# Three small edits to a convolution and gated-MLP kernel: a one-column buffer moved to the end of the declarations, the last tile's output handled by blocks, and the first transposes tied to an earlier convolution step

## The chip, the cores and the metric

The kernel runs on one core of a Trainium2 chip. The metric is the device time of one execution in microseconds (us). Before the change it is 1363.15 us, the median of three runs (1363.05 to 1363.18).

## The reference

Two stages follow each other. The first is a causal convolution over 7 positions whose taps are a softmax over `weight_gen`, one set of taps for each position and each of 8 heads. The second is a gated MLP over 16384 tokens of width 192 with 1536 hidden columns.

```python
def _attn_ref(x, weight_gen):                 # x (4, 4096, 192), weight_gen (4, 4096, 8, 7)
    ...
    w = np.exp(weight_gen - np.max(weight_gen, axis=-1, keepdims=True))
    w = w / (np.sum(w, axis=-1, keepdims=True) + 1e-09)
    ...                                       # x padded with 6 zero rows ahead of each sequence
    out = np.einsum('bshk,bskhg->bshg', w, x_unf)

def _moe_ref(x, w_gate, w_val, w_out):        # (192, 1536), (192, 1536), (1536, 192)
    gate = 1.0 / (1.0 + np.exp(-(x @ w_gate)))
    val = x @ w_val
    return (gate * val @ w_out).astype(np.float32)
```

## The kernel before

Each partition holds 128 consecutive tokens, and the work goes in 32 tiles of 4 tokens for each partition, 512 tokens in all. Two tiles make a pair, and there are 16 pairs. Each engine has its instructions written out by hand: the first pairs and the last ones in full, those between as a hardware loop. Semaphores alone join the engines.

For a tile VectorE (DVE) runs 14 convolution steps, `CONV` in the code, each of which adds one to the semaphore `conv_step`. Seven multiply `x_in` with `taps` into `acc` or `tap_x`, five add into `acc`, step 13 writes `attn_main` (the first 128 of the 192 columns) and step 14 writes `attn_rem` (the other 64). The result must then be transposed. For the first five tiles TensorE (PE) does it in `turn`, where half 0 turns the four blocks of `attn_main` into the PSUM bank `turn_ps`, and half 1 turns `attn_rem`. For the other tiles DVE transposes blocks of 32 and 24 small DMAs (`shuffle`, issued by SyncE's queue) move the blocks.

ScalarE (ACT) casts the turned tile into `a_hi` and `a_rem`, DVE forms the remainders `a_lo` and the other half of `a_rem`. These split operands stand in for a product in full float32.

PE then does for each of 12 chunks `j` of the hidden columns ten matmuls of 512 columns into `up_ps` (five for the gate, five for the value; `up_half`, L761), ACT takes the sigmoid, DVE multiplies (`hid`), ACT and DVE split the product into `h_hi` and `h_lo`, and `down` adds the chunk's share of the output to `y_ps`. `y_ps` has four PSUM banks, one for each block `b` of 128 tokens. In each bank columns 0 to 191 (`0:D`) and 192 to 383 (`D:2D`) hold two partial sums that must be added in the end. `down` runs two matmuls for each block, L791 with 384 columns and L794 with 192.

When a tile is through, ACT copies two banks at a time to `y_parts` (`copy_y`, L401), DVE adds the two partial sums (`add_y`, for the last tile L724), and SyncE's queue stores the tile (for the last tile L343, two DMAs of two blocks each).

At the start PE has nothing to compute until tile 0 is convolved. It waits for convolution steps 6 to 13 of tile 0 in turn, and after each it runs two matmuls of 512 columns on weights that are already there (`warm`, L802), whose result is overwritten. Behind these 16 matmuls stand the four transposes of `attn_main` (L739) and the two of `attn_rem` (L742), and behind them the first matmuls of tile 0, `first_up`.

Of the kernel before, what the change touches and what calls it, by code (L numbers as in the profile page):

```python
# [12 lines left out]
P = 128  # L13


def dynamic_conv_glu_kernel(nc, x, weight_gen, w_gate, w_val, w_out, out):
# [49 lines left out]
    with ExitStack() as ctx:  # L66
        def sb(name, shape, dt):
            return ctx.enter_context(nc.sbuf_tensor(name, shape, dt))

        def sem(name):  # L70
            return ctx.enter_context(nc.semaphore(name))
# [10 lines left out]
        w2_raw = sb("w2_raw", [P, FC, D], F32)  # L82
        w2_parts = sb("w2_parts", [P, FC, 2, D], F32R)

        spark = sb("spark", [P, 1], F32)
        top = sb("top", [P, 2 * TI, H], F32)
        total = sb("total", [P, 2 * TI, H], F32)
        share = sb("share", [P, 2 * TI, H], F32)
# [19 lines left out]
        h_lo = [sb(f"h_lo{i}", [P, N], F32R) for i in range(HB)]  # L108
        y_parts = sb("y_parts", [P, TI, 2, D], F32)
        y = [sb(f"y{i}", [P, TI, D], F32) for i in range(2)]  # L110

        def bank(name):
            return ctx.enter_context(nc.psum_tensor(name, [P, 512], F32))
# [41 lines left out]
        y_half_done = sem("y_half_done")  # L155
        y_copied = sem("y_copied")
        y_done = sem("y_done")
        y_tail_done = sem("y_tail_done")
        stored = [sem(f"stored{i}") for i in range(2)]

# [12 lines left out]
        def static(v):  # L173

            return isinstance(v, int)
# [68 lines left out]
        def _(sp):  # L244
# [94 lines left out]
            for pair in range(PAIRS - 3, PAIRS):  # L339
                pair_steps(pair)  # L340
            for half in range(2):
                sp.wait_ge(y_tail_done, half + 1)
                sp.dma_start(out_rows[:, (SPAN - TI + 2 * half) * D:(SPAN - TI + 2 * half + 2) * D],  # L343
                             y[1][:, 2 * half:2 * half + 2].rearrange("p i d -> p (i d)")).then_inc(stored[1], 16)
            sp.wait_ge(stored[0], 16 * PAIRS)
# [9 lines left out]
        @block.scalar  # L355
        def _(act):
            def exp(pair):

                act.wait_ge(less_top, pair + 1)
                act.activation(expo[:], expo[:], ACT.Exp).then_inc(exp_done, 1)  # L360

            def a_parts_hi(pair, i, half):

                if by_dma(pair, i):
                    n = dma_tile(pair, i)
                    if half == 0:
                        act.wait_ge(main_landed, 16 * MAIN_DMAS * (n + 1))
                        act.copy(a_hi[i][:], turned_main[:]).then_inc(a_hi_done, 1)
                    else:
                        act.wait_ge(rem_landed, 16 * REM_DMAS * (n + 1))  # L370
                        act.copy(a_rem[i][0:REM], turned_rem[:]).then_inc(a_hi_done, APARTS - 1)
                    return
                act.wait_ge(turned, 4 * pair + 2 * i + half + 1)
                bank = turn_bank(pair, i, half)
                if half == 0:
                    act.copy(a_hi[i][:], bank[:]).then_inc(a_hi_done, 1)  # L376
                else:
                    for low in range(2):
                        rows = slice(low * REM, (low + 1) * REM)
                        act.copy(swapped(a_rem[i][rows, :], low),  # L380
                                 bank[rows, 0:N // 2].rearrange("p (m n) -> p m n", m=2)).then_inc(a_hi_done, 1)

            def sigmoid(s, k):

                act.wait_ge(gate_done, s + 1)
                act.activation(sig[k % 2][:], gate_ps(k)[:], ACT.Sigmoid).then_inc(sig_done, 1)  # L386

            def hidden_hi(s, k):
                act.wait_ge(hid_done, s + 1)
                wait(act, y_part_done, s - HB + 1)  # L390
                act.copy(h_hi[k % HB][:], hid[k % 2][:]).then_inc(h_hi_done, 1)  # L391

            def copy_y(pair, i, half):

                t = 2 * pair + i
                if half == 0:
                    act.wait_ge(y_half_done, t + 1)
                    wait(act, y_done, t)
                else:
                    act.wait_ge(y_part_done, FC * (t + 1))  # L400
                act.copy(y_parts[:, 2 * half:2 * half + 2].rearrange("p i a d -> p i (a d)"),  # L401
                         y_ps[:, 2 * half:2 * half + 2, 0:2 * D]).then_inc(y_copied, 1)

            def w1_parts_hi(q):
                cols = slice(2 * q * P, (2 * q + 2) * P)
                act.wait_ge(w1_loaded[[low <= 2 * q < past for low, past in GROUPS].index(True)], 96)
                act.copy(w1_hi[:, :, :, cols], w1_raw[:, :, :, cols]).then_inc(w1_hi_done, 1)

            act.wait_ge(spark_set, 1)
            act.activation(spark[:], spark[:], ACT.Exp)  # L410
            act.wait_ge(halo_zero, 1)
            for b in range(2, P // PER_BATCH):
                halo_of_batch(act, 0, b)
            halo_of_ends(act, 0)
            exp(0)
            w1_parts_hi(0)
            w1_parts_hi(1)
            act.wait_ge(w2_loaded, 16)
            act.copy(w2_parts[:, :, 0], w2_raw[:]).then_inc(w2_hi_done, 1)
            for half in range(2):  # L420
                a_parts_hi(0, 0, half)
            for s in range(2):
                sigmoid(s, s)
                hidden_hi(s, s)
                w1_parts_hi(2 + s)

            def tiles(pair, last):


                first = isinstance(pair, int) and pair == 0  # L430
                for k in range(2, 2 * FC + 2):
                    s = 2 * FC * pair + k
                    there = k < 2 * FC or not last
                    if there:
                        sigmoid(s, k)
                    if first and k % FC == FC - 1:
                        a_parts_hi((k + 1) // (2 * FC), (k + 1) // FC % 2, 1)
                    exp_at = {0: EXP_AT_FIRST, 1: EXP_AT_SECOND}[pair] if static(pair) and pair < 2 else EXP_AT
                    if k == exp_at and not last:
                        exp(pair + 1)  # L440
                    if k % FC == 1:
                        copy_y(pair, k // FC - 1, 0)
                    if there:
                        hidden_hi(s, k)
                    if k % FC == 1:
                        copy_y(pair, k // FC - 1, 1)
                    if first and k in (3, 5):
                        w1_parts_hi(4 + (k - 3) // 2)
                    for half in range(1 if first else 2):
                        if k == turn_at(pair, half):  # L450
                            a_parts_hi(pair, 1, half)
                        elif k == FC + turn_at(pair, half) and not last:
                            a_parts_hi(pair + 1, 0, half)

            tiles(0, False)
            tiles(1, False)
            with nc.Fori(2, PAIRS - 1, engines=[act.engine], hint_back_edge=True) as pair:
                tiles(pair, False)
            tiles(PAIRS - 1, True)

        @block.vector
        def _(dve):
# [255 lines left out]
            tiles(PAIRS - 2, False)  # L718
            tiles(PAIRS - 1, True)
            dve.wait_ge(stored[1], 16 * (PAIRS - 1))  # L720
            for half in range(2):
                blocks = slice(2 * half, 2 * half + 2)
                dve.wait_ge(y_copied, 2 * (TILES - 1) + half + 1)
                dve.tensor_tensor(y[1][:, blocks], y_parts[:, blocks, 0], y_parts[:, blocks, 1], ALU.add)\  # L724
                    .then_inc(y_tail_done, 1)

        @block.tensor
        def _(pe):
            def turn(pair, i, half):


                t = 2 * pair + i
                pe.wait_ge(conv_step, CONV * (t + 1))
                bank = turn_bank(pair, i, half)
                if bank is turn_ps:
                    wait(pe, a_lo_done, APARTS * t + half)
                if half == 0:
                    for b in range(TI):
                        mm = pe.transpose(bank[:, b * P:(b + 1) * P], attn_main[:, b], ident[:])  # L739
                else:  # L740
                    for m in range(TI // 2):
                        mm = pe.transpose(bank[:, m * P:(m + 1) * P],  # L742
                                          attn_rem[:, 2 * m:2 * m + 2].rearrange("p i d -> p (i d)"), ident[:])
                mm.then_inc(turned, 1)
# [37 lines left out]
            def down(pair, k):  # L782
# [4 lines left out]
                for b in range(TI):  # L787
                    if j == 0 and b % 2 == 0:
# [4 lines left out]
                              start=(j == 0), stop=False, skip_group_check=True)  # L793
                    mm = pe.matmul(y_ps[:, b, 0:D], h_lo[k % HB][:, cols], w2_parts[:, j, 0],  # L794
                                   start=False, stop=(j == FC - 1), skip_group_check=True)
                    if j == FC - 1 and b == 1:
                        mm.then_inc(y_half_done, 1)
                mm.then_inc(y_part_done, 1)

            def warm():  # L800

# [1 line left out]
                          start=True, stop=True, skip_group_check=True)  # L803

            pe.wait_ge(w1_hi_done, 1)
            for n in range(CONV - 8, CONV):
                pe.wait_ge(conv_step, n)
                for _ in range(2):
                    warm()
# [59 lines left out]
```

## Time and profile before

| | |
|---|---|
| median of the runs | 1363.15 us |
| the profiled execution's own time | 1362.98 us |
| its span, first to last instruction | 1361.2 us |
| busy: PE, PE weight loads, DVE, ACT | 1342.8, 1167.2, 1025.1, 600.3 us |
| first real matmul (L761) starts | 20.99 us |
| last matmul starts | 1356.77 us |
| last output DMA is issued | 1358.61 us |

The span is what the trace holds. The execution's own time is 1.8 us longer, which lies around the span. A matmul's row starts where the array takes it up and ends when its result has come through, so rows of neighbouring matmuls overlap, and the spacing of their starts tells the rate. PEld is the weight load of a matmul, which runs beside the matmul ahead of it.

### The profile page before, as it was taken

The numbers are of one execution on the slowest core, as the hardware profiler recorded it, in microseconds if no ns is written. First come the engines' busy times: TensorE is split into PE (matmuls) and PEld (weight loads), VectorE is DVE, ScalarE is ACT, GpSimd is POOL, SyncE is SP. The second block draws the span as 40 slices with busy tenths as digits, with TensorE's granted clock in tenths as the row PEclk, the third lists the DMA queues.
The fourth block names the chain that finished last, engine by engine and source line by source line (L and its number), as shares of the span: only waits on it lengthen the run. The fifth ranks groups of instructions, "written<-read, shape, count | busy, mean of one in ns | idle before, by whom it ended". The sixth has DMA issues, their size and how long they took to land.

```text
span 1361.2 us, 20097 instructions
## 1 busy us (share of the span) xinstructions
PE 1342.8 (99%) x6958; PEld 1167.2 (86%) x6958; DVE 1025.1 (75%) x1479; ACT 600.3 (44%) x957; POOL 0.7 (0%) x6
## 2 busy tenths in 40 slices
PE   6999999999999999999999999999999999999998
PEld 4888888888888888888888888888888888888887
DVE  8887877777777778777787777787777777777743
ACT  4544444444543445444354443544444454344443
POOL 0000000000000000000000000000000000000000
PEclk9999999999999999999999999999999999999999
DMA  7110111201112111121011111111120111101000
GB/s 227 37 41 20 41 37 53 59 20 47 55 40 59 23 46 53 40 59 52 20 53 49 47 52 23 53 47 47 52 58 21 46 56 40 52 22 46 20 13 24
DMA packets 109361, 63.00 MB, mean 46 GB/s; under 512 B 95136, under 2 KB 100124, under 8 KB 109336
## 3 DMA queue, kind: packets, MB, share of 16 engines
q1 hardware_dynamic: 109238, 62.38, 16.1%
q10 hardware_dynamic: 98, 0.30, 0.1%
q8 instruction: 14, 0.23, 0.1%
q14 instruction: 11, 0.09, 0.0%
HBM read 39.43 MB, written 12.58 MB: 38 GB/s over the span
## 4 chain that ended last, share of the span: by engine, by line
PE 96%; SPq 1%; DVE 1%; issue 1%; DMA 0%; ACT 0%; ACTq 0%; DVEq 0%
PE up_ps L761 65%; PE y_ps L791 21%; PE y_ps L794 10%; SPq L298 1%; PE y_ps L802 0%; DMA x_in<-in_x_dram 0%; SPq L304 0%; DVE tap_x L218 0%; ACT sig L386 0%; DMA turned_rem<-flip_rem 0%; DVE acc L223 0%; DVE hid L553 0%; DVE x_in L563 0%; DVE h_lo L557 0%; PE turn_ps L739 0%
## 5 line engine op out<-in xcount | busy, mean ns | idle before, releaser
L553 DVE TENSOR_TENSOR hid<-up_ps,sig 128x512 f32<-128x512 f32 x384 | 265.6, 692 | 269.0 <-PE up_ps L761 114.8
L791 PE MATMUL y_ps<-w_parts,h_hi 128*128 128x384 f32 x1536 | 460.0, 354 | 0.0
L391 ACT CAST h_hi<-hid 128x512 fp32r<-128x512 f32 x384 | 237.9, 620 | 444.3 <-DVE hid L553 430.1
L794 PE MATMUL y_ps<-w_parts,h_lo 128*128 128x192 f32 x1536 | 384.8, 251 | 0.0
L386 ACT ACTIVATE sig<-up_ps 128x512 f32<-128x512 f32 x384 | 230.4, 600 | 258.5 <-PE up_ps L761 258.1
L761 PE MATMUL up_ps<-a_hi,w_hi 128*128 128x512 f32 x768 | 310.8, 405 | 0.9 <-ACT a_hi L376 0.5
L794 PEld LDWEIGHTS y_ps<-w_parts,h_lo 128*128 128x128 f32 x1536 | 292.5, 190 | 14.7
L761 PE MATMUL up_ps<-a_lo,w_hi 128*128 128x512 f32 x768 | 303.5, 395 | 0.0
L761 PE MATMUL up_ps<-a_rem,w_hi 128*128 128x512 f32 x768 | 303.5, 395 | 0.0
L761 PE MATMUL up_ps<-a_hi,w_lo 128*128 128x512 f32 x768 | 303.4, 395 | 0.0
L791 PEld LDWEIGHTS y_ps<-w_parts,h_hi 128*128 128x128 f32 x1536 | 288.4, 188 | 16.6 <-DVE h_lo L557 0.2
L557 DVE TENSOR_TENSOR h_lo<-hid,h_hi 128x512 fp32r<-128x512 f32 x384 | 264.2, 688 | 48.8 <-ACT h_hi L391 45.5
L761 PE MATMUL up_ps<-a_rem,w_lo 128*128 128x512 f32 x768 | 300.5, 391 | 0.0
L218 DVE TENSOR_TENSOR tap_x<-x_in,taps 128x768 f32<-128x768 f32 x192 | 182.3, 950 | 0.0
L761 PEld LDWEIGHTS up_ps<-a_rem,w_lo 128*128 128x128 f32 x768 | 144.0, 188 | 35.8
L761 PEld LDWEIGHTS up_ps<-a_rem,w_hi 128*128 128x128 f32 x768 | 143.6, 187 | 35.9 <-DVE a_rem L544 0.3
L761 PEld LDWEIGHTS up_ps<-a_lo,w_hi 128*128 128x128 f32 x768 | 143.9, 187 | 32.8
L761 PEld LDWEIGHTS up_ps<-a_hi,w_hi 128*128 128x128 f32 x768 | 144.2, 188 | 19.5 <-DVE w_lo L568 0.8
L761 PEld LDWEIGHTS up_ps<-a_hi,w_lo 128*128 128x128 f32 x768 | 145.4, 189 | 16.8
L223 DVE TENSOR_TENSOR acc<-acc,tap_x 128x768 f32<-128x768 f32 x160 | 151.8, 949 | 0.0
L401 ACT COPY y_parts<-y_ps 128x768 f32<-128x768 f32 x64 | 51.2, 802 | 35.2 <-PE y_ps L794 35.2
L218 DVE TENSOR_TENSOR acc<-x_in,taps 128x768 f32<-128x768 f32 x32 | 30.4, 949 | 0.2 <-DMA x_in<-in_x_dram 0.2
(47 smaller groups left out, 322.5 us busy)
## 6 DMA issues: line engine op xcount, KB each, us to landing
x_in<-in_x_dram SPq DMA_DIRECT2D x30, 960.0 KB
out_dram<-y SPq DMA_DIRECT2D x31, 384.0 KB, 2.3
turned_main<-flip_main SPq DMA_DIRECT2D x432, 16.0 KB, 1.8
gen<-in_weight_gen_dram SPq DMA_DIRECT2D x16, 224.0 KB, 4.6
turned_rem<-flip_rem SPq DMA_DIRECT2D x216, 16.0 KB, 1.8
w_raw<-in_moe_w_out_dram SPq DMA_DIRECT2D x1, 1152.0 KB, 6.4
w_raw<-in_moe_w_gate_dram SPq DMA_DIRECT2D x6, 128.0 KB, 6.5
w_raw<-in_moe_w_val_dram SPq DMA_DIRECT2D x6, 128.0 KB, 6.6
```

The source lines that it names most:

```text
L218: return eng.tensor_tensor(dst[:, rows].rearrange("p i (h g) -> p i h g", h=H), heads[:, rows], weights[:, rows].unsqueeze(3).to_broadcast ...
L223: return eng.tensor_tensor(dst[:, rows], acc[:, rows, cols], tap[:, rows, cols], ALU.add)
L298: sp.dma_start(turned_main[c * BLK:(c + 1) * BLK].rearrange("p (b q j) -> p b q j", b=TI, j=BLK)[:, :, q], flip_main[q * BLK:(q + 1) * BLK ...
L386: act.activation(sig[k % 2][:], gate_ps(k)[:], ACT.Sigmoid).then_inc(sig_done, 1)
L391: act.copy(h_hi[k % HB][:], hid[k % 2][:]).then_inc(h_hi_done, 1)
L401: act.copy(y_parts[:, 2 * half:2 * half + 2].rearrange("p i a d -> p i (a d)"), y_ps[:, 2 * half:2 * half + 2, 0:2 * D]).then_inc(y_copied, 1)
L553: dve.tensor_tensor(hid[k % 2][:], val_ps(k)[:], sig[k % 2][:], ALU.mult).then_inc(hid_done, 1)
L557: dve.tensor_tensor(h_lo[k % HB][:], hid[k % 2][:], h_hi[k % HB][:].bitcast(F32), ALU.subtract).then_inc(h_lo_done, 1)
L761: mm = pe.matmul(ps[:], w, a[:], start=(n == 0), stop=(n == 4))
L791: pe.matmul(y_ps[:, b, 0:2 * D], h_hi[k % HB][:, cols], w2_parts[:, j].rearrange("p a d -> p (a d)"), start=(j == 0), stop=False, skip_gro ...
L794: mm = pe.matmul(y_ps[:, b, 0:D], h_lo[k % HB][:, cols], w2_parts[:, j, 0], start=False, stop=(j == FC - 1), skip_group_check=True)
```

## The change

1. `spark`, a buffer of one float for each partition, is declared behind all others in place of ahead of `top`. The allocator gives each buffer a start at a multiple of 32 bytes, so the built program has `top` and everything declared after it (all of `taps`, `acc`, `attn_*`, `flip_*`, `turned_*`, `a_*`, `sig`, `hid`, `h_*`, `y_parts`, `y`) 32 bytes lower: `top` starts at byte 137344 in place of 137376. The buffers ahead of it, `x_in` and all weights among them, stay.
2. For the last tile of the last pair ACT no longer copies two banks whole, twice. It copies for each block only columns `D:2D`, as soon as that block's last matmul is through, and DVE adds this copy to columns `0:D`, which it reads from PSUM. The two stores wait for two blocks each.
3. `turn` for half 0 waits for step 13 of the convolution in place of step 14, and the two warm matmuls that waited for step 13 are gone.

```diff
-        spark = sb("spark", [P, 1], F32)
         top = sb("top", [P, 2 * TI, H], F32)
...
         y = [sb(f"y{i}", [P, TI, D], F32) for i in range(2)]
+
+        spark = sb("spark", [P, 1], F32)
...
             for half in range(2):
-                sp.wait_ge(y_tail_done, half + 1)
+                sp.wait_ge(y_tail_done, 2 * (half + 1))
...
+            def copy_last_y(b):
+
+                act.wait_ge(y_block_done, b + 1)
+                wait(act, y_done, TILES - 1)
+                act.copy(y_parts[:, b, 1], y_ps[:, b, D:2 * D]).then_inc(y_block_copied, 1)
...
-                    if k % FC == 1:
+                    if k % FC == 1 and there:
                         copy_y(pair, k // FC - 1, 0)
...
-                    if k % FC == 1:
+                    if k % FC == 1 and there:
                         copy_y(pair, k // FC - 1, 1)
...
             tiles(PAIRS - 1, True)
+            for b in range(TI):
+                copy_last_y(b)
...
-            for half in range(2):
-                blocks = slice(2 * half, 2 * half + 2)
-                dve.wait_ge(y_copied, 2 * (TILES - 1) + half + 1)
-                dve.tensor_tensor(y[1][:, blocks], y_parts[:, blocks, 0], y_parts[:, blocks, 1], ALU.add)\
-                    .then_inc(y_tail_done, 1)
+            for b in range(TI):
+                dve.wait_ge(y_block_copied, b + 1)
+                dve.tensor_tensor(y[1][:, b], y_ps[:, b, 0:D], y_parts[:, b, 1], ALU.add).then_inc(y_tail_done, 1)
...
-                pe.wait_ge(conv_step, CONV * (t + 1))
+                pe.wait_ge(conv_step, CONV * (t + 1) - 1 + half)
...
-                    if j == FC - 1 and b == 1:
+                    if static(pair) and pair == PAIRS - 1 and k == 2 * FC - 1:
+                        mm.then_inc(y_block_done, 1)
+                    elif j == FC - 1 and b == 1:
                         mm.then_inc(y_half_done, 1)
-                mm.then_inc(y_part_done, 1)
+                    elif b == TI - 1:
+                        mm.then_inc(y_part_done, 1)
...
             pe.wait_ge(w1_hi_done, 1)
-            for n in range(CONV - 8, CONV):
+            for n in range(CONV - 8, CONV - 1):
                 pe.wait_ge(conv_step, n)
                 for _ in range(2):
                     warm()
```

Line numbers differ between the two programs by up to 12, since lines were added. The first place is PE's program from its last warm matmuls to the first real ones, before:

```order
13 L802 MATMUL y_ps<-w_hi 128x512 [waits conv_step]
14 L802 MATMUL y_ps<-w_hi 128x512
15 L802 MATMUL y_ps<-w_hi 128x512 [waits conv_step]
16 L802 MATMUL y_ps<-w_hi 128x512
17 L739 MATMUL turn_ps<-ident,attn_main 128x128 [waits conv_step,ident_done]
18 L739 MATMUL turn_ps<-ident,attn_main 128x128 x3
19 L742 MATMUL up_ps<-ident,attn_rem 128x128 [waits conv_step]
20 L742 MATMUL up_ps<-ident,attn_rem 128x128
21 L761 MATMUL up_ps<-a_hi,w_hi 128x512 [waits a_hi_done,w1_lo_done]
```

The same place in the changed program:

```order
13 L814 MATMUL y_ps<-w_hi 128x512 [waits conv_step]
14 L814 MATMUL y_ps<-w_hi 128x512
15 L748 MATMUL turn_ps<-ident,attn_main 128x128 [waits conv_step,ident_done]
16 L748 MATMUL turn_ps<-ident,attn_main 128x128 x3
17 L751 MATMUL up_ps<-ident,attn_rem 128x128 [waits conv_step]
18 L751 MATMUL up_ps<-ident,attn_rem 128x128
19 L770 MATMUL up_ps<-a_hi,w_hi 128x512 [waits a_hi_done,w1_lo_done]
```

Two matmuls are gone, the transposes have moved up behind the 14th warm matmul, and nothing else changed places there.

The second place is the end of ACT's and of DVE's programs, before (290 and 291 are ACT's, 532 and 533 DVE's):

```order
288 L386 ACTIVATE sig<-up_ps 128x512 [waits gate_done]
289 L391 CAST h_hi<-hid 128x512 [waits y_part_done,hid_done]
290 L401 COPY y_parts<-y_ps 128x768 [waits y_done,y_half_done]
291 L401 COPY y_parts<-y_ps 128x768 [waits y_part_done]
...
531 L557 TENSOR_TENSOR h_lo<-hid,h_hi 128x512 [waits h_hi_done]
532 L724 TENSOR_TENSOR y<-y_parts 128x384 [waits y_copied,stored1]
533 L724 TENSOR_TENSOR y<-y_parts 128x384 [waits y_copied]
```

The same place in the changed program:

```order
288 L389 ACTIVATE sig<-up_ps 128x512 [waits gate_done]
289 L394 CAST h_hi<-hid 128x512 [waits y_part_done,hid_done]
290 L411 COPY y_parts<-y_ps 128x192 [waits y_done,y_block_done] x4
...
531 L568 TENSOR_TENSOR h_lo<-hid,h_hi 128x512 [waits h_hi_done]
532 L734 TENSOR_TENSOR y<-y_ps,y_parts 128x192 [waits y_block_copied,stored1]
533 L734 TENSOR_TENSOR y<-y_ps,y_parts 128x192 [waits y_block_copied] x3
```

Two copies of 768 columns became four of 192, and two additions of 384 columns became four of 192 that read one operand from PSUM. All rows between these two places are the same in both programs on every engine, apart from line numbers.

## Rows read from the trace of the kernel before

**Rows 1.** The page, part 1: busy us, share, instructions by engine

```profile
PE 1342.8 (99%) x6958; PEld 1167.2 (86%) x6958; DVE 1025.1 (75%) x1479; ACT 600.3 (44%) x957; POOL 0.7 (0%) x6
```

**Rows 2.** The page, part 4: the chain that ended last, by engine

```profile
PE 96%; SPq 1%; DVE 1%; issue 1%; DMA 0%; ACT 0%; ACTq 0%; DVEq 0%
```

**Rows 3.** Busy time by stretch: us, engines with counts, clock, DMA, GB/s

```profile
21.00:1357.00 1336.00, 1335.36 (x6936) 1162.37 (x6936) 1006.46 (x1453) 592.35 (x949) 0.00 (x0) 1.00 0.15 43
```

**Rows 4.** Timeline: start, length, engine, line; what came before transposes and `first_up`

```profile
18.14 0.69 DVE L223 TENSOR_TENSOR attn_main<-acc,tap_x 128x512 f32<-128x512 f32 x1
18.89 0.47 PEld L802 LDWEIGHTS y_ps<-w_hi 128*128 128x128 f32 x2 [0.22 <-DVE attn_main L223]
19.09 1.22 DVE L568 TENSOR_TENSOR w_lo<-w_raw,w_hi 128x1024 fp32r<-128x1024 f32 x1
19.62 0.60 PE L739 MATMUL turn_ps<-ident,attn_main 128*128 128x128 f32 x4
20.26 0.58 ACT L376 CAST a_hi<-turn_ps 128x512 fp32r<-128x512 f32 x1 [1.42 <-PE turn_ps L739]
20.99 0.47 PE L761 MATMUL up_ps<-a_hi,w_hi 128*128 128x512 f32 x1 [0.55 <-ACT a_hi L376]
```

**Rows 5.** Timeline of PE: all 16 warm matmuls, then the last two alone

```profile
13.04 6.74 PE L802 MATMUL y_ps<-w_hi 128*128 128x512 f32 x16 [13.04 <-DVE acc L223]
...
19.16 0.39 PE L802 MATMUL y_ps<-w_hi 128*128 128x512 f32 x1
19.39 0.39 PE L802 MATMUL y_ps<-w_hi 128*128 128x512 f32 x1
```

**Rows 6.** Timeline of the last tile's end, engine by engine

```profile
1356.77 0.25 PE L794 MATMUL y_ps<-w_parts,h_lo 128*128 128x192 f32 x1
...
1356.49 0.80 ACT L401 COPY y_parts<-y_ps 128x768 f32<-128x768 f32 x1 [1.63 <-PE y_ps L794]
1357.18 0.80 ACT L401 COPY y_parts<-y_ps 128x768 f32<-128x768 f32 x1
...
1357.39 0.56 DVE L724 TENSOR_TENSOR y<-y_parts 128x384 f32<-128x384 f32 x1 [1.81 <-ACT y_parts L401]
1358.02 0.56 DVE L724 TENSOR_TENSOR y<-y_parts 128x384 f32<-128x384 f32 x1
...
1357.97 0.34 SPq L343 DMA_DIRECT2D out_dram<-y  x1
1358.61 0.56 SPq L343 DMA_DIRECT2D out_dram<-y  x1
...
DMA to landing us min/median/max: 2.1/2.2/2.2
```

**Rows 7.** Groups by line and shape: busy us, mean ns of one, idle before

```profile
L223 DVE TENSOR_TENSOR attn_main<-acc,tap_x 128x512 f32<-128x512 f32 x32 | 21.8, 682 | 0.0
L223 DVE TENSOR_TENSOR attn_rem<-acc,tap_x 128x256 f32<-128x256 f32 x32 | 13.4, 418 | 0.0
L568 DVE TENSOR_TENSOR w_lo<-w_raw,w_hi 128x1024 fp32r<-128x1024 f32 x6 | 7.3, 1217 | 0.0
L380 ACT CAST a_rem<-turn_ps 64x256 fp32r<-64x256 f32 x8 | 2.9, 366 | 0.1
L376 ACT CAST a_hi<-turn_ps 128x512 fp32r<-128x512 f32 x5 | 2.9, 580 | 1.4 <-PE turn_ps L739 1.4
```

**Rows 8.** Timeline of PE, early `up_ps` matmuls behind a wait

```profile
22.86 0.39 PE L761 MATMUL up_ps<-a_rem,w_lo 128*128 128x512 f32 x1
23.09 0.39 PE L761 MATMUL up_ps<-a_rem,w_hi 128*128 128x512 f32 x1
```

**Rows 9.** Timeline, pair 14: a late shuffle on SyncE's queue, and PE behind it

```profile
1218.89 7.70 SPq L304 DMA_DIRECT2D turned_rem<-flip_rem  x8
...
1228.79 0.25 PE L794 MATMUL y_ps<-w_parts,h_lo 128*128 128x192 f32 x1
1229.35 0.50 PE L761 MATMUL up_ps<-a_hi,w_hi 128*128 128x512 f32 x1 [0.32 <-DVE a_rem L531]
```

More of the change, by code:

```diff
@@ L157, in dynamic_conv_glu_kernel @@
         y_done = sem("y_done")
+        y_block_done = sem("y_block_done")
+        y_block_copied = sem("y_block_copied")
         y_tail_done = sem("y_tail_done")
```

## The prediction, made before the change was run

> **What bounds the kernel now.** I read the page's busy shares first, then its chain of work, then busy time by stretch, then the timeline at the two ends. PE is busy for 99% of the span, the next engine for 75% [rows 1]. The chain that ended last is 96% PE [rows 2]. By stretch, PE is busy for 1335.36 of the 1336.00 us between 21 and 1357 us [rows 3]. So that stretch is one long row of matmuls, and an edit can shorten it only if a matmul itself gets cheaper or if one of its few waits goes. What is left is the head, 20.99 us until the first real matmul [rows 4], and the tail from the last matmul (1356.77 + 0.25 = 1357.02) to the end of the span at 1361.2 us [rows 6]. The edits of the warm matmuls and of the last tile lie in exactly these two. Everything behind the first real matmul is a chain through PE, so a head that is shorter by some amount moves all of it, and the whole tail, sooner by that amount.
>
> **The head: two warm matmuls out, the transposes sooner.** The chain here is: `attn_main` is written, PE turns it, ACT casts `a_hi`, PE starts. `attn_main` is through at 18.14 + 0.69 = 18.83, and the next PE row, the weight load of the 15th warm matmul, starts at 18.89 [rows 4]. The 16 warm matmuls start at 13.04, the last two of them at 19.16 and 19.39, and the first transpose at 19.62 [rows 4, 5]. So the first 14 took (19.16 − 13.04) / 14 = 0.44 us each for 512 columns, 1.2 columns a nanosecond, which is TensorE's lower level of 1.2 GHz; the last two took 0.23 each, the level of 2.4 GHz. At the lower level two warm matmuls last 0.87 us, as long as one step of the convolution, so PE worked them off late and without a pause. The 15th and 16th are what stood between the end of the 14th at 19.16 and the first transpose at 19.62.
>
> With those two gone the transpose has its input at 18.83 and may load weights at 18.89, but the array is taken by the 14th until 19.16. So the gain isn't the 0.51 us between the two weight loads but 19.62 − 19.16 = 0.46 us; I take 0.45. Half 1 needs step 14, which starts behind step 13 and takes 418 ns for 256 columns [rows 7], so it is through by 19.3 at the latest, while the four transposes hold PE from 19.17 to 19.6: no wait appears. From there each thing follows: `a_hi` is cast at 19.81 in place of 20.26, and the first real matmul could start at 20.54 in place of 20.99. It also waits for `w1_lo`, whose DVE instruction runs from 19.09 to 20.31 whatever the transposes do [rows 4]. That is 0.23 us ahead of 20.54, so it isn't the new bound; it would become one if the head gained 0.65 us. DVE's `a_lo` waits for the same instruction and then for `a_hi`, and moves by the same 0.45. Bounds: 0 below (if something I don't see holds `first_up`), 0.6 above (the clock rises earlier than in this execution, and the 14th ends sooner).
>
> **The tail: the last tile by blocks.** Before, the last matmul of block 3 is through at 1357.02; ACT's first copy holds the engine, so the second starts at 1357.18 and ends at 1357.98; DVE adds from 1358.02 to 1358.58; the DMA is issued at 1358.61 [rows 6]. After, three durations are new.
> - ACT copies 192 columns from PSUM. 256 columns took 366 ns and 512 took 580 [rows 7], 0.84 ns a column, so 192 take 312 ns.
> - DVE adds 192 columns. 256 took 418 and 512 took 682 [rows 7], 1.03 a column, so 352 ns. That one operand lies in PSUM is not new to DVE here: I add nothing.
> - The lag from an engine's end to the next one's start is 0.04 (1357.98 to 1358.02) to 0.11 us (1357.29 to 1357.39) [rows 6].
>
> For block 3: ACT starts at 1357.02 + 0.04 = 1357.06 and ends at 1357.37. Blocks follow each other at PE's pace of 0.29 us (the row of 1356.49 is ACT's start behind block 1, block 3 is 0.57 later), and a copy of 768 columns kept ACT from the next for 0.69 (1356.49 to 1357.18), so one of 192 keeps it for well under 0.29 and no copy queues. DVE, whose additions of 0.35 us overlap a little as rows of one engine do here, starts at 1357.41 to 1357.48 and ends at 1357.76 to 1357.83. The DMA goes out 0.03 later, at 1357.79 to 1357.86, if SyncE's queue is free. The first half's DMA goes out at about 1357.27 and takes 0.34 to 0.6 us of that queue, so it may hold the second until 1357.87. Against 1358.61 the gain is 0.74 to 0.82 us. Both DMAs are of the same size as before and land in 2.1 to 2.2 us [rows 6]; the slower of them takes 0.1 back. I take 0.75. Bounds: 0.55, with the longest lag and the slower landing; 0.82 above. A loss has no place here: ACT and DVE have no other work at that time.
>
> **The buffers 32 bytes lower.** I take 0. The tests in the trace are operations whose tiles all stayed, against those whose tiles all moved. DVE: L568 reads and writes only weights, which stay, 1217 ns for 1024 columns; `attn_main` and `attn_rem` lie behind `spark`, 682 for 512 and 418 for 256 [rows 7]. From 256 to 512 a column costs 1.03 ns, from 512 to 1024 it costs 1.04. One line goes through both kinds, so nothing in DVE is paid for where they lie. PE: the warm matmuls stream `w1_hi`, which stays, and their rows are 0.39 us long and 0.23 apart once the clock is up [rows 5]; the early `up_ps` matmuls stream `a_rem`, which moves, and behind a wait of their own they are 0.39 long and 0.23 apart as well [rows 8]. If the move made DVE or ACT faster it would still lie under PE's 99%. If it made PE faster or slower, 3840 matmuls of `up` would each count: 1 ns is 3.8 us. That is why this edit, and no other, has cases far from my number; the equal rows leave them little room.
>
> The Trainium skill's Vector Engine (DVE) Microarchitecture Reference, section 5.2 on measured stream behaviour, says that streams whose pairs of words start on an odd word cost 1.30 ns a column in place of 1.054. By it a one-word buffer could be costing DVE a fifth of its speed. The trace disagrees that it does here, at 1.03 ns a column behind `spark`. By the row the sum gets nothing, and by that rule it would get nothing either, since DVE is not what PE waits for.
>
> **Sum.** 0.45 + 0.75 = 1.20 us. The profiled execution took 1362.98 us around its span of 1361.2, so it would come to 1361.78. The median of the runs is 0.17 above it, 1363.15, and I predict that less 1.20: 1361.95 us, or 0.09% less. A change of 0.2%, 2.7 us, is about what a measurement of this kernel can tell from none, and this is less than half of that.
>
> **Rivals.**
> 1. *The clock rises later, and the change costs time.* In this execution the level had risen by 19.16, behind six us of warm matmuls without a gap [rows 5]. In the changed kernel PE's work ahead of that is the same, but two matmuls fewer follow, and six short transposes come in their place, then a pause of 0.7 us. If the chip needs more than it got by 19.16, the first real matmuls run at 0.43 in place of 0.23 us each, and a stretch of L us at the lower level loses about 0.46 L. If it takes as long again as the warm matmuls took, 6 us, it loses 2.8, and with the gains of 1.2 the time is 1364.8 us. It decides for slower by over 0.2% from L = (2.7 + 1.2)/0.46 = 8.5 us. Against it speaks that the rows show the level up at 19.16, before the removed matmuls ran, and that it stayed up through the same pause before. Chance 0.05, half of it beyond 0.2%.
>  The Trainium skill's TensorE: Matmul & The Clock Gate, part 4 on PE-mode transpose, says that a transpose "doesn't count as PE-busy the same way". By it the changed kernel has less of what raises the clock. The trace has the level up before the first transpose, so this execution doesn't show which holds.
> 2. *Only one end pays.* The head's gain alone gives 1362.7, the tail's alone 1362.4. For the head this happens if `a_hi` isn't what held `first_up`: the row of 20.99 names it with 0.55 us of waiting [rows 4]. For the tail, if the landing takes up what the issue gained. Chance 0.12.
> 3. *A stall in the long stretch goes, or a new one comes, because times and places moved.* In pair 14 SyncE's queue needed 7.70 us for eight issues, PE got `a_rem` late, and the first matmul of a tile started 0.56 us behind the one ahead in place of some 0.09 [rows 9]. Without it the sum is 1361.5; a second one of the kind gives 1362.4. A transfer from lower addresses might also land sooner, with the same result. Chance 0.10.
> 4. *The 32 bytes speed up or slow down the matmuls.* At 1 ns each the time is 1358.1 or 1365.8. Chance 0.03.
>
> **How the numbers follow.** The sum as it stands has 0.70, rival 1 has 0.05, rival 2 has 0.12, rival 3 has 0.10, rival 4 has 0.03. The likeliest case spans 1361.95 ± 0.3 by the bounds of its two terms. To hold 8 in 10 the range takes in the lone gains and the vanished stall, and some scatter of the runs, which is 0.2 us: 1361.2 to 1363.1. Faster by over 0.2%: 0.02, from rival 4. Slower by over 0.2%: 0.03, from rivals 1 and 4. Within it: 0.95.
>
> **What the changed profile would show.** Head: 14 warm matmuls, the first transpose at about 19.17 and the first real matmul at about 20.54, with the wait still on `a_hi` and not on `w1_lo`. If the first transpose starts at 18.9 the warm matmuls were not late any more; if its spacing is 0.2 in place of 0.11 us, the clock was low. Middle: PE busy for all but 1 us, from first to last real matmul the same 1336 us, DVE and ACT groups with the same mean duration. Tail: four copies of about 0.31 us at PE's pace, the last addition ending about 0.8 us behind the last matmul's end, the second DMA issued about 0.8 us behind it, where it was 1.59. The prediction is wrong if the middle changes by more than 1 us, for which I have no mechanism but rivals 3 and 4.

## The result, and the profile after

The changed kernel takes 1354.33 us (median of four runs, 1354.05 to 1354.81) against 1363.16 (1363.05 to 1363.59): a ratio of 0.9935, 95% interval 0.9918 to 0.9952. It is 8.8 us faster where I had forecast 1.2 and a range that ended at 1361.2. The interval lies below 0.998 as a whole, so the change is clear of the 0.2% that I had taken as the mark. The profiled execution took 1354.81 us, with a span of 1353.0.

The page's parts 1 and 4, which answer to [rows 1, 2]:

```profile
PE 1334.4 (99%) x6956; PEld 1163.3 (86%) x6956; DVE 1025.4 (76%) x1481; ACT 599.9 (44%) x959; POOL 0.7 (0%) x6
...
PE 95%; SPq 2%; DVE 1%; issue 1%; DMA 1%; ACT 0%; ACTq 0%; DVEq 0%
```

PE still bounds the kernel with 99%, but it is busy for 8.4 us less with only two matmuls fewer. Busy time by stretch says where, the middle as in [rows 3]:

```profile
21.00:1349.00 1328.00, 1326.76 (x6933) 1158.45 (x6934) 1006.90 (x1453) 592.00 (x949) 0.00 (x0) 1.00 0.15 43
```

The long stretch is 8 us shorter for the same matmuls. From the first real matmul to the start of the last one it was 1356.77 − 20.99 = 1335.78 us; the timelines below give 1349.45 − 21.11 = 1328.34. The same 1000 us of both kernels, first of the kernel before:

```profile
200.00:1200.00 1000.00, 1000.00 (x5192) 871.53 (x5191) 764.51 (x1106) 444.72 (x710) 0.00 (x0) 1.00 0.16 45
```

and of the changed kernel:

```profile
200.00:1200.00 1000.00, 1000.00 (x5224) 873.94 (x5223) 769.04 (x1113) 449.37 (x716) 0.00 (x0) 1.00 0.16 45
```

PE is busy throughout in both, at the granted clock of 1.00, and starts 5224 matmuls where it started 5192. The chain of work shows it chunk by chunk; these are the ten `up` matmuls of three chunks each, before:

```profile
702.11 2.34 PE up_ps L761 x10
...
705.57 2.34 PE up_ps L761 x10
...
709.04 2.34 PE up_ps L761 x10
```

and after:

```profile
701.43 2.33 PE up_ps L770 x10
...
704.87 2.33 PE up_ps L770 x10
...
708.32 2.33 PE up_ps L770 x10
```

I call the time from a chunk's first `up` matmul to the next chunk's the **period**. Two periods took 6.93 us and now take 6.89. Averaged between 195 and 1190 us it was 3466.7 ns and is 3446.7, to 1 ns the same in every chunk there, whatever DVE does in it. 20.0 ns times 384 chunks is 7.7 us. Of the 20.0 ns the ten `up` matmuls gave 9.2 and the eight of `down` 10.8.

The head, start of `first_up` (L770) and what leads to it, to be held against [rows 4, 5]:

```profile
8.13 0.96 DVE L221 TENSOR_TENSOR acc<-x_in,taps 128x768 f32<-128x768 f32 x1 [0.69 <-DMA x_in<-in_x_dram]
...
13.58 6.33 PE L814 MATMUL y_ps<-w_hi 128*128 128x512 f32 x14 [13.58 <-DVE acc L226]
19.72 0.62 PE L748 MATMUL turn_ps<-ident,attn_main 128*128 128x128 f32 x4
...
21.11 0.47 PE L770 MATMUL up_ps<-a_hi,w_hi 128*128 128x512 f32 x1 [0.55 <-ACT a_hi L379]
```

The same first convolution step of the kernel before:

```profile
7.60 0.96 DVE L218 TENSOR_TENSOR acc<-x_in,taps 128x768 f32<-128x768 f32 x1 [0.21 <-DMA x_in<-in_x_dram]
```

In this execution `x_in` landed 0.53 us later. From that step to the first real matmul it is 12.98 us, where it was 13.39: the edit gained 0.41, and the late landing hid it. The 14 warm matmuls took (19.72 − 13.58) / 14 = 0.44 us each, the lower level of the clock to the last, where the 15th and 16th before had the higher one. The tail, to be held against [rows 6]:

```profile
1349.45 0.25 PE L803 MATMUL y_ps<-w_parts,h_lo 128*128 128x192 f32 x1
...
1349.74 0.32 ACT L411 COPY y_parts<-y_ps 128x192 f32<-128x192 f32 x1
...
1350.11 0.35 DVE L734 TENSOR_TENSOR y<-y_ps,y_parts 128x192 f32<-128x192 f32 x1
...
1350.49 0.48 SPq L346 DMA_DIRECT2D out_dram<-y  x1
...
DMA to landing us min/median/max: 2.0/2.0/2.1
```

From the last matmul's start to the second DMA it is 1.04 us, where it was 1.84; to the end of the span 3.52 in place of 4.39. So of 8.2 us of span 7.4 come from the middle and 0.87 from the tail, and the head gave nothing in this execution.

### The profile page after: what moved, and what is told of

It is laid out like the page before. It is cut to its first block, busy times and chain, and to the rows that moved or that the text cites. A ratio compares the mean times of both kernels' runs of the same rounds, so it can differ in the third digit from the quotient of the medians.

```text
span 1353.0 us, 20100 instructions
## 1 busy us (share of the span) xinstructions
PE 1334.4 (99%) x6956; PEld 1163.3 (86%) x6956; DVE 1025.4 (76%) x1481; ACT 599.9 (44%) x959; POOL 0.7 (0%) x6
## 4 chain that ended last, share of the span: by engine, by line
PE 95%; SPq 2%; DVE 1%; issue 1%; DMA 1%; ACT 0%; ACTq 0%; DVEq 0%
PE up_ps L770 64%; PE y_ps L800 21%; PE y_ps L803 10%; SPq L301 1%; SPq L307 1%; PE y_ps L814 0%; DMA x_in<-in_x_dram 0%; DMA turned_rem<-flip_rem 0%; DVE tap_x L221 0%; ACT sig L389 0%; DVE hid L564 0%; DVE acc L226 0%; DVE flip_main L528 0%; DVE x_in L574 0%; DVE a_rem L542 0%
## 5 line engine op out<-in xcount | busy, mean ns | idle before, releaser
L770 PE MATMUL up_ps<-a_hi,w_hi 128*128 128x512 f32 x768 | 310.2, 404 | 1.4 <-DVE a_rem L542 0.8
L770 PE MATMUL up_ps<-a_rem,w_hi 128*128 128x512 f32 x768 | 304.1, 396 | 0.0
L770 PE MATMUL up_ps<-a_hi,w_lo 128*128 128x512 f32 x768 | 302.3, 394 | 0.0
L770 PE MATMUL up_ps<-a_lo,w_hi 128*128 128x512 f32 x768 | 301.6, 393 | 0.0
L770 PE MATMUL up_ps<-a_rem,w_lo 128*128 128x512 f32 x768 | 299.5, 390 | 0.0
L770 PEld LDWEIGHTS up_ps<-a_rem,w_hi 128*128 128x128 f32 x768 | 143.9, 187 | 34.5 <-DVE a_rem L555 0.3
L770 PEld LDWEIGHTS up_ps<-a_rem,w_lo 128*128 128x128 f32 x768 | 144.3, 188 | 33.6
L770 PEld LDWEIGHTS up_ps<-a_lo,w_hi 128*128 128x128 f32 x768 | 144.3, 188 | 32.2
L770 PEld LDWEIGHTS up_ps<-a_hi,w_hi 128*128 128x128 f32 x768 | 143.9, 187 | 20.0 <-DVE a_rem L542 1.3
L770 PEld LDWEIGHTS up_ps<-a_hi,w_lo 128*128 128x128 f32 x768 | 145.4, 189 | 14.6
```

Source lines behind the costliest of these rows:

```text
L770: mm = pe.matmul(ps[:], w, a[:], start=(n == 0), stop=(n == 4))
```

## The experiments

**Layout or order of work.** The first two kernels take the change apart. Theory A: it is where the tiles lie; my expectations take it as a price for an operand that starts 32 bytes past a multiple of 64. Theory B: PE fell into another rhythm because it was started differently.

```diff
 e1: the kernel before
-        spark = sb("spark", [P, 1], F32)      # ahead of top
+        spark = sb("spark", [P, 1], F32)      # behind y
 e2: the changed kernel
-        spark = sb("spark", [P, 1], F32)      # behind y
+        spark = sb("spark", [P, 1], F32)      # ahead of top
```

> The kernel before with only the one-column buffer moved to the end, so that all tiles behind the weights lie 32 bytes lower, at multiples of 64. Theory A (a matmul costs more where the moving or the stationary operand starts 32 bytes past a multiple of 64): the steady period of one hidden chunk falls from 3466.7 to 3446.7 ns as in the changed kernel, and the time is about 1363.15 - 7.7 = 1355.5 us. Theory B (the period is a rhythm that PE falls into at the start, set by the two matmuls less and the earlier transposes): the period stays 3466.7 and the time 1363.2.

> The changed kernel with the one-column buffer back ahead of the others: only the edits at the head and at the tail. Theory A: period 3466.7 ns, time 1363.15 - 1.2 = 1361.95 us, the sum of the prediction. Theory B: period 3446.7 and a time of about 1354.3.

Measured: e1 1355.18 us, period 3446.7, ratio 0.9927 (0.99 to 0.9953). e2 1361.64 us, period 3466.7, ratio 0.9989 (0.9975 to 1.0004). Theory B falls: the period goes with the buffer, at either way of starting. Busy time by stretch of e1, then of e2:

```profile
200.00:1200.00 1000.00, 1000.00 (x5224) 873.96 (x5223) 769.01 (x1113) 449.54 (x716) 0.00 (x0) 1.00 0.16 45
```

```profile
200.00:1200.00 1000.00, 1000.00 (x5195) 871.57 (x5194) 764.18 (x1106) 445.46 (x710) 0.00 (x0) 1.00 0.16 45
```

Head and tail alone are 1.5 us, less than that ratio's interval can tell from none; the rows at both ends are what shows them. The three edits don't add up exactly: 8.0 and 1.5 us apart, 8.8 together. In the profiled executions `x_in` came later for the changed kernel than for any of the three others, and its stall in pairs 14 and 15 was longer; what the rest is stays open.

**Start or distance.** All of these are the kernel before or e1 with a few bytes declared in between.

```diff
 e3: the kernel before (tiles 64 bytes above those of e1)
         spark = sb("spark", [P, 1], F32)
+        pad = sb("pad", [P, 8], F32)
 e4: the kernel before, e5: e1
+        pad = sb("pad", [P, 8], F32)
         w1_raw = sb("w1_raw", [P, 2, 2, F], F32)
 e8: e1 (32 elements, 128 bytes), e11: e1 (64 elements, 256 bytes)
+        pad = sb("pad", [P, 32], F32)
         top = sb("top", [P, 2 * TI, H], F32)
```

> The kernel before with 32 bytes more ahead of the tiles, so that they lie 64 bytes above those of the changed kernel, again at a multiple of 64 but not of 128. Theory A: period 3446.7 ns, about 1355.5 us. Theory A2 (a multiple of 128 is what counts): some period above 3446.7, 3466.7 if it is all or nothing. Theory C (a distance between the addresses of tiles and weights that are read at the same time, not the start of one): cannot be told, some third period.

> The kernel before with 32 bytes more ahead of the weights: the weights now lie 32 bytes past a multiple of 64, the other tiles at a multiple of 64. In up the stationary operand is off and the moving one is not; in down it is the other way round. Theory A with both operands counting alike: about 3466.7 ns, 1363 us. Theory A with only the moving operand: the ten matmuls of up go back to what they are in the changed kernel and the eight of down get slower. Theory C (the distance of the two operands modulo 64 counts): the same as before, 3466.7.

> The kernel with only the one-column buffer moved, and 32 bytes ahead of the weights: weights and tiles both lie 32 bytes past a multiple of 64, and their distance is what it is in the changed kernel. Theory A (each operand's own start counts, mod 64): worse than with one of them off, a period of 3487 ns or more and some 1367 us or more. Theory C (only the distance of the stationary and the moving operand counts, mod 64 or 128): 3446.7 ns and about 1355.2 us, as with the one-column buffer moved alone.

> The one-column buffer moved, and 128 bytes ahead of the tiles, so that all tiles lie 128 bytes higher against the weights. A rule modulo 64 or 128 gives the changed kernel's period again, 3446.7 ns and 1355.2 us. If the distance counts beyond 128 (0 gave 3446.7, 64 gave 3440.0), another period, and the way it moves says whether more distance keeps helping.

> The one-column buffer moved, and all tiles 256 bytes higher against the weights. If the pattern repeats every 256 bytes: the changed kernel's period, 3446.7 ns, about 1355.2 us. If not, a new period, and more than 256 bytes of the address count.

Measured: e3 1352.82 us, e4 1367.01, e5 1355.23, e8 1365.04, e11 1355.28. e5 decides against theory A: weights and tiles both lie 32 bytes past a multiple of 64, and period and all 18 spacings are those of e1, to the array's cycle. What counts is a distance to the weights, and in the long stretch PE alone reads the weights, so it is one between PE's own operands. e5's row for the same 1000 us:

```profile
200.00:1200.00 1000.00, 1000.00 (x5225) 874.01 (x5224) 768.85 (x1114) 448.97 (x715) 0.00 (x0) 1.00 0.16 45
```

The rows of e8, of e11 and of e4:

```profile
200.00:1200.00 1000.00, 1000.00 (x5184) 875.12 (x5183) 762.98 (x1104) 444.00 (x708) 0.00 (x0) 1.00 0.16 45
...
200.00:1200.00 1000.00, 1000.00 (x5223) 873.97 (x5223) 769.49 (x1113) 449.51 (x715) 0.00 (x0) 1.00 0.16 45
...
200.00:1200.00 1000.00, 1000.00 (x5173) 869.42 (x5172) 760.83 (x1103) 443.38 (x707) 0.00 (x0) 1.00 0.16 45
```

e8 is no repeat of e1, so a rule modulo 64 or 128 falls too. e11 gives e1's spacings again to the cycle, so the distance counts modulo 256 bytes as far as 0 and 256 show it. The chunks bear that out in steps of 512: from one to the next the slice of `w1` moves by 512 bytes and that of `w2_parts` by 1536, and the period stays. e4 has the distance of the kernel before, 32, with weights and tiles both moved. In its profile 49 chunks have 3466.7 ns and 319 have 3480.0; I had expected 3466.7 and 1363 us. The kernel before knows both as well: in its profile tile 1 ran at 3480 and all others at 3466.7. At this distance the executions fall into two groups, 1362.9 to 1363.5 and 1366.9 to 1368.3 us for e4, and the kernel before has both too (1362.6 to 1363.7, 1366.4 to 1367.6), and so has e2, all at a granted clock of 1.00; 13.3 ns times some 320 chunks is the 4.2 us between them. The four executions of the kernel before that stand in the result are all of the lower group. What decides between the groups is not known.

**Which operands.** `up` loads weights from `w1` and streams `a_*`; `down` loads `h_*` as its stationary operand and streams `w2_parts`.

```diff
 e6: e1 (8 elements), e12 (16), e15 (24)
+        pad = sb("pad", [P, 8], F32)
         h_hi = [sb(f"h_hi{i}", [P, N], F32R) for i in range(HB)]
 e7: e1
+        pad = sb("pad", [P, 8], F32)
         a_hi = [sb(f"a_hi{i}", [P, N], F32R) for i in range(2)]
...
+        pad2 = sb("pad2", [P, 24], F32)
         sig = [sb(f"sig{i}", [P, N], F32) for i in range(2)]
 e10: e1 with h_hi and h_lo declared ahead of this
+        pad = sb("pad", [P, 8], F32)
         a_hi = [sb(f"a_hi{i}", [P, N], F32R) for i in range(2)]
 e14: e1 (w1 and a at 32, w2 at 256, h at 288)
+        pad = sb("pad", [P, 8], F32)
         w1_raw = sb("w1_raw", [P, 2, 2, F], F32)
...
+        pad2 = sb("pad2", [P, 56], F32)
         w2_raw = sb("w2_raw", [P, FC, D], F32)
...
+        pad3 = sb("pad3", [P, 8], F32)
         top = sb("top", [P, 2 * TI, H], F32)
```

> The one-column buffer moved, and 32 bytes ahead of h_hi: only the stationary operand of down (h_hi, h_lo) is off by 32 bytes, the operands of up are as in the changed kernel. The eight matmuls of down take 1112.5 ns there and 1123.3 in the kernel before. If the price is paid operand by operand: up stays 2334, down goes to about 1123, the period to 3457, the time to about 1359. If it is a rhythm of the whole chunk: some other split, and up changes although its operands did not.

> The other half: the moving operand of up (a_hi, a_lo, a_rem) is off by 32 bytes, the tiles of down lie 128 bytes higher than in the changed kernel and so again at a multiple of 64. If the price is paid operand by operand: up goes from 2334 to about 2343 ns, down stays at 1112.5, the period is 3456 and the time about 1359. If it is a rhythm of the whole chunk: another split.

> The missing corner of the square: a_hi, a_lo and a_rem 32 bytes past a multiple of 64, h_hi and h_lo at a multiple of 256 from the weights. For this h is declared ahead of a, so the tiles also lie 10 to 12 KiB away from where they were, which should not matter if only the address within some hundred bytes counts. If each group had a price of its own, a to 32 costs what it costs with h at 32 (3433.3 to 3466.7, 33 ns), and the period is 3480 ns and the time about 1368. If it is a rhythm of the whole chunk the corner lies anywhere.

> Tiles of up as in the changed kernel, h_hi and h_lo 64 bytes higher. With h at 0 the period is 3446.7, with 32 it is 3433.3, with everything at 64 it is 3440.0. If more distance of h keeps helping, below 3433 and a time below 1350.7; if 32 is special, above it.

> Tiles of up at distance 0, h at 96. The periods at h 0, 32, 64 are 3446.7, 3433.3, 3426.7. If they fall on towards more distance: 3420 ns, about 1345.5 us. If 64 is the best: above 3426.7.

> Which distance counts. Here w1 and the tiles of up are both moved by 32 bytes, w2 stays (modulo 256) and h is 32 bytes past it. Within up the distance of weights and moving tile is 0, within down it is 32, both as in the layout that gave 3433.3 ns (h at 32, 1350.73 us); only the two transitions between up and down have other distances than there. If the operand that PE loads for the next matmul against the operand that the present one streams is what counts: within up and down the same spacings as in that layout, and 3433.3 ns but for the two transitions, at most some 7 ns off, 1350 to 1353 us. If some other distance counts, such as that of a to h or to w2: far from it, by the values seen so far 3447 to 3487 ns.

All layouts, by the distance modulo 256 bytes of `a` from `w1` and of `h` from `w2`; `up` and `down` are the ns from the first `up` matmul to the first of `down`, and from there to the next chunk:

| a, h | period ns | up | down | kernel: us |
|---|---|---|---|---|
| 0, 0 | 3446.7 | 2334 | 1113 | e1 1355.18, e5 1355.23, e11 1355.28 |
| 32, 32 | 3466.7 or 3480.0 | 2343 or 2352 | 1123 or 1128 | before 1363.16, e4 1367.01 |
| 64, 64 | 3440.0 | 2324 | 1116 | e3 1352.82 |
| 128, 128 | 3473.3 | 2339 | 1134 | e8 1365.04 |
| 32, 0 | 3466.7 | 2352 | 1115 | e10 1362.71 |
| 32, 128 | 3486.7 | 2358 | 1129 | e7 1370.24 |
| 0, 32 | 3433.3 | 2311 | 1123 | e6 1350.73 |
| 0, 32 (e14) | 3433.3 | 2308 | 1125 | e14 1350.33 |
| 0, 64 | 3426.7 | 2302 | 1125 | e12 1347.93 |
| 0, 96 | 3440.0 | 2303 | 1137 | e15 1352.87 |

My expectation of a price for each operand missed in e6, e7 and e10: moving `h` alone made `up` 23 ns faster, whose operands had not moved, and moving `a` costs 20 ns with `h` at 0 and 33 with `h` at 32. e7 was also not the test of `a` alone that I meant it to be, since it puts `h` at 128, which e8 shows to be another place than 0. So no price for each operand by itself adds up, and the chunk goes as one rhythm. With `a` at 0, the best of the four places tried for `h` is 64 (e12); at 96 (e15) the period is longer again. e14 has the period that e6 has. Four `up` matmuls in the middle of a chunk, e6:

```profile
702.97 0.39 PE L762 MATMUL up_ps<-a_rem,w_lo 128*128 128x512 f32 x1
703.20 0.39 PE L762 MATMUL up_ps<-a_hi,w_hi 128*128 128x512 f32 x1
703.42 0.39 PE L762 MATMUL up_ps<-a_hi,w_lo 128*128 128x512 f32 x1
703.65 0.39 PE L762 MATMUL up_ps<-a_lo,w_hi 128*128 128x512 f32 x1
```

and e14:

```profile
703.02 0.39 PE L764 MATMUL up_ps<-a_rem,w_lo 128*128 128x512 f32 x1
703.24 0.39 PE L764 MATMUL up_ps<-a_hi,w_hi 128*128 128x512 f32 x1
703.47 0.39 PE L764 MATMUL up_ps<-a_hi,w_lo 128*128 128x512 f32 x1
703.70 0.39 PE L764 MATMUL up_ps<-a_lo,w_hi 128*128 128x512 f32 x1
```

Both step by 0.227 us, where these three steps take 0.231 to 0.235 in the kernel before, and the periods are equal, though every distance but those within `up` and within `down` differs. So the distance between the stationary and the streamed operand, within `up` and within `down`, is what sets these spacings. Next to where `up` and `down` meet the spacings do differ: the first of `up` is 252.5 ns in e6 and 258.3 in e14, the last 235.0 and 226.7, the first of `down` 175.0 and 178.3, and with smaller ones beside them the differences cancel. Each matmul's own two operands lie to each other there as before. What differs is the distance between operands of neighbouring matmuls, such as the stationary one that PE loads for the next matmul and the one that it streams in the present. That speaks for this pair, but within `up` and `down` no run tells it from a matmul's own pair, so it is argued and not shown.

**The best layout with all edits.** e9 is the changed kernel with e6's pad, e13 with e12's.

> The changed kernel, all its edits, with 32 bytes ahead of h_hi as in the fastest layout so far. If layout on one side and head and tail on the other add up: the period is 3433.3 ns as there, and the time is that layout's 1350.73 less the 1.5 us that the head and tail edits alone gave (1363.17 to 1361.64), 1349.2 us.

> The changed kernel, all its edits, with 64 bytes ahead of h_hi. If layout and the head and tail edits add up: period 3426.7 ns and 1347.93 - 1.5 = 1346.4 us.

Measured: e9 1349.28 us, 0.9885 of before (0.9866 to 0.9903); e13 1346.84 us, 0.9869 (0.9848 to 0.9891), period 3426.7. Both beat the changed kernel, and here layout and the other edits add up to within 0.5 us.

## Why the prediction was wrong, step by step

- *PE bounds the kernel, and the middle is one row of matmuls*: right, and it is why 1.1 ns for each matmul (20.0 / 18) became 7.7 us.
- *The head, 0.45*: right. 0.41 from the first convolution step on; e13 has 12.78 us there where e12 has 13.23. The limit behind it I had misplaced: I set the end of `w_lo` (20.31) against the start of `first_up` (20.54), 0.23 us, where it must be set against the end of `a_hi`'s cast (19.81 + 0.58 = 20.39), 0.08 us. In e2 it is reached. `w_lo` ends there at 18.93 + 1.22 = 20.15, `a_hi` at 20.13, and the row of `first_up` names `w_lo`:

```profile
18.92 0.60 PE L748 MATMUL turn_ps<-ident,attn_main 128*128 128x128 f32 x4
18.93 1.22 DVE L579 TENSOR_TENSOR w_lo<-w_raw,w_hi 128x1024 fp32r<-128x1024 f32 x1
...
19.55 0.58 ACT L379 CAST a_hi<-turn_ps 128x512 fp32r<-128x512 f32 x1 [0.53 <-PE turn_ps L748]
...
20.28 0.47 PE L770 MATMUL up_ps<-a_hi,w_hi 128*128 128x512 f32 x1 [0.55 <-DVE w_lo L579]
```

- *The tail, 0.75*: right in size. The copy took 319 ns for an expected 312, the addition 350 for 352; the issue came 0.80 sooner behind the last matmul's start, and the landing 0.1 faster, 0.87 in all. That is past my upper bound of 0.82. From the last matmul's start to the end of the span e12 takes 4.30 us and e13 3.67, which is 0.63, so the ends scatter by more than the 0.05 that the bound missed by.
- *The buffers 32 bytes lower, "I take 0"*: this step failed, and it alone put the time outside the range. It measured −7.7 us by the period, and −8.0 between the medians of e1 and the kernel before. Three things were wrong in it. I compared operations one by one for a price of their own start, and PE has two operands in hand at once, of which one moved and one stayed. I counted the 3840 matmuls of `up` alone, and the 3072 of `down` gave more than half. And I held "0.23 apart" against "0.23 apart" [rows 5, 8] as proof, when 1 ns for each matmul is 3.8 us by the very sentence behind it: rows rounded to 10 ns can't exclude that. DVE and ACT did keep their times, as the rows said (683 ns for `attn_main`). The rule on odd words that I set beside them had no part in it: 32 bytes are eight words, so no start moved between an even and an odd word.
- *Rival 4* named the right cost, cheaper matmuls, with an assumed price of 1 ns for `up` alone and the number 1358.1, and it had 0.03. It is the rival for which no row gave a bound, and it should have held the range open downwards.
- *The clock* (rival 1) stayed up once it had risen, through the transposes and the pause to `first_up`, though no warm matmul of this execution had run at the higher level. *The stall in pairs 14 and 15* (rival 3) grew a little: the four chunks there lost 0.70 us before and 1.26 now.

The Trainium skill's TensorE: Matmul & The Clock Gate, part 2 on what happens when you issue a matmul, says that "Loading the next tile's weights doesn't steal SBUF read bandwidth from the running matmul". The runs disagree as far as time goes: at the same columns the period goes from 3426.7 to 3486.7 ns by where the two operands lie to each other. What it is inside the chip that makes the distance count was not tried, and stays open.

## What to carry to other kernels

Where one engine is busy for 99%, an edit that touches the place of its operands is worth pricing by the nanosecond over all its instructions, and no equality of rounded rows prices it: count starts in a long stretch instead. In a kernel of back-to-back float32r matmuls try a few pads of 32 or 64 bytes between the groups of tiles that are loaded and those that are streamed; here they span 22 us between the best and the worst layout at no cost in work. Which pad is best has to be measured, as more distance was not always better. Judge such a kernel's other edits at a fixed layout, since any new small buffer moves it.

## What the hardware showed that I had not expected

The 7424 columns of a chunk would take 3093 ns at one for each cycle of 2.4 GHz, and the measured periods are 333 to 393 ns above it, always a multiple of 16 cycles of that clock (8224 to 8368 in all). The period is the same at distances 0 and 256 bytes, isn't monotonic between them, and one distance (32, 32) has two steady rhythms, 3466.7 and 3480.0, between which tiles of one execution and whole executions differ.
